# Attention in units of 128 queries by 4 heads, with plain query copies and four phases of block means

## What was changed

There are still 24 units, but each is 128 queries (two tiles of 64) by 4 heads (two pairs), in four phases of six units: a phase is one batch and one half of the heads. Keys are scaled by 1/8 once, by ScalarE, eight calls of 128x800, and the queries are then only copied, each half of the partitions by itself, into a tile whose other half was zeroed once. The padding columns are gone (120 columns instead of 128). The value tiles are twelve instead of eight, of the same size, filled in two loads of 96 x 256 each. The block means of each phase are eight products of 256 columns on TensorE, and the three summing steps of GpSimd are gone. The order of the loads is new. The small constant 1e-9 is added by a reduction over two columns instead of by a scalar addition. The rest of the kernel is as it was, but for the places in the loop at which weights and activations are split.

```diff
     QT = 64
-    UPB = S // QT
-    UNITS = B * UPB
+    TILES = 2
+    HP = PAIRS // 2
+    SUB = TILES * HP
+    UPP = S // (TILES * QT)
+    PHASES = 2 * B
+    UNITS = PHASES * UPP
     KEYS = QT + 2 * WIN
-    COLS = P
+    COLS = KEYS + NB
     KPAD = S + 2 * WIN
-    QPART = 3
-    QCOLS = S // QPART
-    RK, RV, RP = 4, 4, 3
-    VJ = 8
+    QPIECE = 2
+    QCOLS = S // QPIECE
+    HALF = DM // 2
+    RK, RP = 4, 3
+    RV = 2 * UPP
+    VJ, VA = 8, 2
     VP = S // VJ
-    assert KEYS + NB <= COLS and UNITS == 24
+    assert COLS == 120 and UNITS == 24 and UPP == 6
...
-        KSUM1_AT = {8: 0, 9: 1, 10: 2, 11: 3}
-        VSUM_AT = {13: 0, 14: 1, 15: 2}
-        MEANS1_AT, VM_DIRECT = 14, 2
+        IN_AT = {11: 0, 13: 1, 15: 2}
+        XSPLIT_AT = {14: 0, 16: 1, 18: 2, 20: 3}
+        OUT0_AT = 21
+        KSCALE_AT = {1: (0, 2), 2: (0, 3), 8: (1, 0), 9: (1, 1), 12: (1, 2), 13: (1, 3)}
+        MEANS_AT = {5: 1, 9: 2, 15: 3}
+        VM_DIRECT = (2, 1, 1, 1)
...
+            def share_means(h):
+                done, n = sum(VM_DIRECT[:h + 1]), VM_DIRECT[h]
+                sp.wait_ge(vm_sb, done)
+                if h >= 2:
+                    sp.wait_ge(av_done, (h - 1) * UPP)
+                first = h % 2 * UPP
+                src = vW[KEYS:COLS, first:first + 1, :, :].rearrange("p a j c -> p a (j c)")
+                dst = vW[KEYS:COLS, first + n:first + UPP, :, :].rearrange("p a j c -> p a (j c)")
+                sp.dma_start(dst, src.broadcast_to([NB, UPP - n, DM])).then_inc(vm_shared[h], 16)
...
             load_k(0, 0)
+            load_k(0, 1)
             load_q(0, 0)
-            for p in range(1, PAIRS):
-                load_k(0, p)
             load_natv(0)
-            for t in range(RV):
-                load_v(t)
+            for u in range(3):
+                load_v(u)
+            load_k(0, 2)
+            load_k(0, 3)
+            load_v(3)
+            load_natv(1)
+            load_v(4)
+            load_v(5)
             load_q(0, 1)
-            load_q(0, 2)
+            load_q(1, 0)
+            share_means(0)
+            for u in range(UPP, 2 * UPP):
+                load_v(u)
+            load_q(1, 1)
+            load_k(1, 0)
+            load_k(1, 1)
+            load_q(2, 0)
             sp.wait_ge(vm_done, 1)
-            load_natv(1)
-            load_v(RV)
-            for p in range(PAIRS):
-                load_k(1, p)
-            load_v(RV + 1)
-            load_q(1, 0)
-            load_v(RV + 2)
+            load_natv(2)
+            share_means(1)
+            for u in range(2 * UPP, 2 * UPP + 3):
+                load_v(u)
+            load_k(1, 2)
+            load_k(1, 3)
+            load_v(2 * UPP + 3)
             for c in range(STAGES):
...
                 if u >= RK:
                     pool.wait_ge(s_psum, u - RK + 1)
-                pool.tensor_copy(kW[:, r, :, 0:KEYS], kT[:, b, :, t * QT:t * QT + KEYS])
-                if b == 1 and t < RK:
+                if u >= 1:
+                    pool.wait_ge(kq_ready, u)
+                for j in range(TILES):
+                    lo = (t * TILES + j) * QT
+                    ins = pool.tensor_copy(kW[:, r, j * HP:(j + 1) * HP, 0:KEYS], kT[:, b, half * HP:(half + 1) * HP, lo:lo + KEYS])
+                ins.then_inc(k_copied, 1)
+                if u >= UPP and t < RK:
                     if t == 0:
-                        pool.wait_ge(ksum1_ready, PAIRS)
-                    pool.tensor_copy(kW[:, r, :, KEYS:KEYS + NB], ksum1[:, :, :])
+                        pool.wait_ge(ksum_done, h * HP + HP)
+                    for j in range(TILES):
+                        ins = pool.tensor_copy(kW[:, r, j * HP:(j + 1) * HP, KEYS:COLS], ksum[:, h, :, :])
+                    ins.then_inc(k_copied, 1)
+                extra = max(0, min(u + 1 - UPP, RK)) + max(0, min(u + 1 - 2 * UPP, RK)) + max(0, min(u + 1 - 3 * UPP, RK))
                 if u == 0:
-                    pool.wait_ge(cst_in, 32)
+                    pool.wait_ge(q_zero, 1)
                 for o in range(2):
-                    ins = pool.tensor_scalar(qb[:, r, :, o, :], qd[:, b, part, :, at:at + QT], own[:, o:o + 1], None, ALU.mult)
+                    own = slice(o * D, (o + 1) * D)
+                    if o == 1:
+                        pool.wait_ge(k_copied, u + 1 + extra)
+                    ins = pool.tensor_copy(qb[own, r, :, o, :].rearrange("p (j a) c -> p j a c", j=TILES),
+                                           qd[own, h, piece, :, at:at + TILES * QT].rearrange("p a (j c) -> p j a c", j=TILES))
                 ins.then_inc(kq_ready, 1)
...
-            def sum_values(step):
-                if step == 0:
-                    pool.wait_ge(natv_in[1], 16)
-                else:
-                    pool.wait_ge(vsum_step, step)
-                n = VJ >> (step + 1)
-                pool.tensor_tensor(natv[0:VP, 0:n, :], natv[0:VP, 0:n, :], natv[0:VP, n:2 * n, :], ALU.add)\
-                    .then_inc(vsum_step, 1)
-
...
+                for j in range(TILES):
+                    for a in range(HP):
+                        for o in range(2):
+                            at = (2 * a + o) * D
+                            ins = mm(OB[i % 2][o * D:(o + 1) * D, (a * TILES + j) * QT:(a * TILES + j + 1) * QT],
+                                     vW[0:COLS, i % RV, j, at:at + D],
+                                     probT[0:COLS, i % 2, j * HP + a, o * QT:(o + 1) * QT], True, True)
                 ins.then_inc(av_done, 1)
 
-            def means(parts, last):
-                for j in parts:
-                    ins = mm(VM[:, :], vavg[0:VP, :], natv[0:VP, j, :], j == 0, j == last)
+            def means(h, rows, last):
+                for j in rows:
+                    src = natv[0:VP, h % 2, j, :]
+                    ins = mm(VM[:, h % 2 * HALF:(h % 2 + 1) * HALF], vavg[0:VP, :], src, j == 0, j == last)
                 if j == last:
                     ins.then_inc(vm_done, 1)
...
-                    means(range(i * VJ // 2, (i + 1) * VJ // 2), VJ - 1)
-                if i == MEANS1_AT:
-                    pe.wait_ge(vsum_step, 3)
-                    pe.wait_ge(vm_sb, VM_DIRECT)
-                    means(range(1), 0)
+                    means(0, range(i * VJ // 2, (i + 1) * VJ // 2), VJ - 1)
+                if i in MEANS_AT:
+                    h = MEANS_AT[i]
+                    pe.wait_ge(natv_in[h % 2], h // 2 * 16 + 16)
+                    if h >= 2:
+                        pe.wait_ge(vm_sb, sum(VM_DIRECT[:h - 1]))
+                    means(h, range(VJ), VJ - 1)
...
+            def scale_k(b, p):
+                act.wait_ge(k_in[b][p], 16)
+                act.activation(kT[:, b, p, :], kT[:, b, p, :], ACT.Copy, scale=SCALE).then_inc(k_scaled, 1)
+
+            def place_means(h):
+                act.wait_ge(vm_done, h + 1)
+                src = VM[KEYS:COLS, h % 2 * HALF:(h % 2 + 1) * HALF].rearrange("p (a c) -> p a c", a=1)
+                for n in range(VM_DIRECT[h]):
...
             def add_eps(i):
                 dve.wait_ge(p_exp, i + 1)
-                dve.tensor_scalar(psum_e[:, i % RP, :], psum_r[:, i % RP, :], 1e-9, None, ALU.add).then_inc(p_eps, 1)
+                dve.tensor_reduce(psum_e[:, i % RP, :], psum_r[:, i % RP, :, :], AX.X, ALU.add).then_inc(p_eps, 1)
```

More of the change, by code:

```diff
@@ L71, in build_kernel @@
     PADIDX = 1 << 16
-    UPG = GRP // QT
+    GROUP_DONE = [UPP + GRP // P, 3 * UPP + 2 * GRP // P - UPP, UNITS]
+    assert GROUP_DONE == [10, 20, 24]
     RING = 4
@@ L216, in build_kernel @@
         q_mem = region(WIN_HI + 8 * KB, WIN_LO)
-        qd = q_mem("qd", [P, B, QPART, PAIRS, QCOLS], F32)
+        qd = q_mem("qd", [P, PHASES, QPIECE, HP, QCOLS], F32)
         v_mem = region(WIN_LO + 8 * KB, WOUT_HI)
-        natv = v_mem("natv", [P, VJ, DM], F32)
-        kW = v_mem("kW", [P, RK, PAIRS, COLS], F32)
+        natv = v_mem("natv", [P, 2, VJ, HALF], F32)
+        cst_bf = v_mem("cst_bf", [P, P + 4 * COLS], BF16)
+        probn = v_mem("probn", [P, 2, SUB, COLS], F32)
+        ksum = v_mem("ksum", [P, PHASES, HP, NB], F32)
         k_mem = region(WOUT_HI + 4 * KB, WOUT_LO)
         kT = k_mem("kT", [P, B, PAIRS, KPAD], F32)
[L223 to L227, removed]
+        nmax = k_mem("nmax", [P, RP, SUB], F32)
+        psum_r = k_mem("psum_r", [P, RP, SUB, 2], F32)
+        psum_e = k_mem("psum_e", [P, RP, SUB], F32)
+        rinv = k_mem("rinv", [P, RP, SUB], F32)
         a_mem = region(WOUT_LO + 4 * KB, XAT)
[L229 to L232, removed]
+        cst = a_mem("cst", [P, 2 * P + 4 * COLS], F32)
+        vW = a_mem("vW", [P, RV, TILES, HALF], F32)
         t_mem = region(TAIL, ARENA)
-        qb = t_mem("qb", [P, RK, PAIRS, 2, QT], F32)
-        probT = t_mem("probT", [P, 2, PAIRS, P], F32)
+        qb = t_mem("qb", [P, RK, SUB, 2, QT], F32)
+        probT = t_mem("probT", [P, 2, SUB, P], F32)
+        kw_mem = region(XAT + 2 * XGRP, XAT + 2 * XGRP + 8 * KB)
```

(170 more changed lines are left out.)

37 lines of the change are left out of this document (16 added, 21 removed).

## The computation

```python
# attention: q, k, v are (2, 8, 768, 64); block 32, window 16, 24 blocks
k_sum = k.reshape(B, H, 24, 32, D).max(axis=3)
v_sum = v.reshape(B, H, 24, 32, D).mean(axis=3)
local = where(abs(i - j) < 16, q @ k.T / 8, -1e9)
blocks = q @ k_sum.T / 8 + log(32)
a = exp(concat([local, blocks]) - max);  a /= a.sum(-1) + 1e-9
x = a @ concat([v, v_sum])                 # to 1536 tokens x 512
# then an MLP:        h = x @ w_in (512 x 2048); g = elu(h); x = g @ w_out
# then 8 experts, one per token (argmax of x @ w_gate):
#   out = gate * sigmoid(x @ w_ogate) * (relu(x @ w1[e]) @ w2[e])
```

## Baseline

| what | before |
|---|---|
| time, median of 3 runs (lowest, highest) | 627.51 us (624.58, 627.89) |
| the profiled execution's own time | 626.38 us |
| its span in the profile | 624.2 us |
| PE, PEld busy | 547.9 us (88%), 448.0 us (72%) |
| DVE, ACT, POOL busy | 269.0, 257.1, 124.8 us (43%, 41%, 20%) |
| mean granted TensorE clock | 0.953 of full speed |
| chain that ended last, by engine | PE 76%, DMA 7%, DVE 6%, issue 3%, POOL 3%, ACT 3% |

### Profiler output for the unedited kernel

One profiled execution on the slowest core, in us unless ns is written; L12 is line 12 of the kernel. 1 busy time (PEld: TensorE's weight loads), 2 busy tenths in 40 slices (PEclk: granted clock), 3 DMA queues, 4 the chain that ended last, 5 costly groups with the idle time before them and its releaser, 6 DMA issues.

```text
span 624.2 us, 9566 instructions
## 1 busy us (share of the span) xinstructions
PE 547.9 (88%) x2919; PEld 448.0 (72%) x2920; DVE 269.0 (43%) x527; ACT 257.1 (41%) x550; POOL 124.8 (20%) x153
## 2 busy tenths in 40 slices
PE   1986598799999999999999998319999999999993
PEld 1575486588888888888888886217788887788872
DVE  3276976344552323432223334727511228862210
ACT  1375376455553333433432335107312228752211
POOL 3674998000000000020000020210211211121001
PEclk9998699899999999999999999658999999999998
DMA  8597023223320000200000330339711117901000
GB/s 271 146 302 203 0 71 112 67 74 97 102 68 1 1 0 1 47 23 0 1 1 0 65 138 1 68 91 394 294 36 35 50 50 236 352 24 51 21 17 22
DMA packets 23297, 55.12 MB, mean 88 GB/s; under 512 B 3535, under 2 KB 3663, under 8 KB 23072
## 3 DMA queue, kind: packets, MB, share of 16 engines
q1 hardware_dynamic: 19744, 46.89, 24.1%
q0 software_dynamic: 3072, 7.15, 3.8%
q10 hardware_dynamic: 448, 0.66, 0.4%
HBM read 48.07 MB, written 7.14 MB: 88 GB/s over the span
## 4 chain that ended last, share of the span: by engine, by line
PE 76%; DMA 7%; DVE 6%; issue 3%; POOL 3%; ACT 3%; SPq 1%; ACTq 0%; DVEq 0%; POOLq 0%
PE bank L553 72%; DMA natv<-in_v 2%; PE bank L737 2%; DMA vW<-in_v 1%; DMA vW<-vW 1%; ACT bank L818 1%; POOL natv L454 1%; DMA estage<-in_w 1%; POOL qb L445 1%; PE bank L718 1%; DVE wexp L987 1%; PE bank L661 1%; DVE nmax L997 1%; DVE psum_e L1002 1%; DMA xg<-x_rows,gidx 1%
## 5 line engine op out<-in xcount | busy, mean ns | idle before, releaser
L553 PE MATMUL bank<-x_hl,win_hi 128*128 128x512 f32 x384 | 118.4, 390 | 0.0
L1161 DVE SCALAR_TENSOR_TENSOR hexp<-hexp,bank 128x512 f32<-128x512 f32 x48 | 33.0, 688 | 145.4 <-ACT hexp L903 145.4
L553 PEld LDWEIGHTS bank<-x_hl,win_hi 128*128 128x128 f32 x384 | 71.9, 188 | 15.0
L901 ACT ACTIVATE hexp<-bank 128x512 f32<-128x512 f32 x48 | 28.7, 598 | 129.2 <-PE bank L553 125.2
L553 PE MATMUL bank<-wout_hi,g_hi 128*128 128x512 f32 x192 | 76.8, 400 | 4.8 <-DVE g_lo L987 4.8
L553 PE MATMUL bank<-wexp,xs_hi 128*128 (+1 forms) x240 | 77.8, 406 | 3.3 <-DVE xs_lo L987 1.4
L553 PE MATMUL bank<-wout_hi,g_lo 128*128 128x512 f32 x192 | 75.5, 393 | 0.0
L553 PE MATMUL bank<-wout_lo,g_hi 128*128 128x512 f32 x192 | 75.3, 392 | 0.0
L553 PE MATMUL bank<-x_hl,win_lo 128*128 128x512 f32 x192 | 74.8, 389 | 0.0
L513 POOL DMA_INDIRECT token_of_place<-tok_id,place x12 | 12.1, 1008 | 285.8 <-DVE place L1125 283.1
L553 PE MATMUL bank<-wexp,hs_hi 128*128 x240 | 58.6, 396 | 1.8 <-ACT hs_hi L811 1.8
(11 more groups left out here) (154 smaller groups left out, 843.9 us busy)
## 6 DMA issues: line engine op xcount, KB each, us to landing
estage<-in_w SPq DMA_DIRECT2D x40, 512.0 KB, 6.5
vW<-in_v SPq DMA_DIRECT2D x24, 192.0 KB, 8.7
stage<-in_w_in SPq DMA_DIRECT2D x16, 256.0 KB, 2.9
stage<-in_w_out SPq DMA_DIRECT2D x16, 256.0 KB, 2.6
kT<-in_k SPq DMA_DIRECT2D x8, 400.0 KB, 6.8
x_rows<-xrow SPq DMA_DIRECT2D x3, 1026.0 KB
qd<-in_q SPq DMA_DIRECT2D x6, 512.0 KB, 8.3
natv<-in_v SPq DMA_DIRECT2D x2, 1536.0 KB, 11.5
```

The costliest lines, as they stand in the source:

```text
L553: return pe.matmul(o, l, r, start=start, stop=stop, skip_group_check=True)
L901: act.activation(hexp[:, F % 2, :], HB[F % 2][:, :], ACT.Relu, scale=-1.0).then_inc(h_neg, 1)
L1161: dve.scalar_tensor_tensor(out=hexp[:, F % 2, :], in0=hexp[:, F % 2, :], scalar=-1.0, in1=HB[F % 2][:, :], op0=ALU.add, op1=ALU.max).then_ ...
```

## Measured

Run time went down by 2.6%.

The kernel after takes 610.08 us, median of 4 runs (608.65 to 614.61), against 626.53 us of the kernel before (624.58 to 627.89): a ratio of 0.9742 with a 95% interval of 0.9706 to 0.9779, that is 16.2 us less (0.0258 x 626.5). Its runs lie further apart than those of before: 6 us from the fastest to the slowest, against 3.3.

The account below looks back on a forecast made before the run. The prediction took attention to be bound by the wait for block means, then by GpSimd between 60 and 80 us; 14 + 11 - 8 - 2 = 15 us gained gave 611 us, range 600 to 621 us.

Parts of the forecast that it names:

- The middle: Attention between 60 and 80 us, where GpSimd holds TensorE back: 11 of the lost 12.6 us counted as gained.
- The start: Wait for the block means at the start of attention: pipeline full at about 24 us instead of 38, 14 us gained.
- The further means: Three further phases of block means on an already full TensorE: 10 us lost, less 2 us for the product that goes.
- VectorE behind GpSimd: A smaller wait of VectorE behind GpSimd may give 2 us more, on top of the summed 15 us.
- The scaling of keys: Scaling of keys in ScalarE may show 2 us in all, counted against the gain.
- The end: End of attention passes straight to a TensorE busy from there on, so all of the 15 us should reach the end.

## Afterwards

### Why the prediction was right, and which of its terms were not

The forecast was 611 us (600 to 621), and the median is 610.08 us, a gain of 16.2 us where 15 were summed. The total is right, but two of its terms were wrong in size, 14 us against 5.6 and 11 against 16.8, and nearly cancelled each other. That the total came so close is in part luck.

**The main cause.** Before the change, GpSimd set the pace of the second half of attention. From 55.8 to about 100 us it worked without a gap: two multiplications of 0.92 us per unit for the queries, one copy of the keys, and in between seven splits of weights and activations at 1.26 us and three summing steps of 8.1 us in all. Four units, 7 to 11, took 27.6 us there instead of the 9.8 that TensorE needs (4 x 2.45), and the granted clock fell to 0.50, the lower of its two levels (1.2 GHz), for the window from 70 to 80 us. TensorE stood idle behind GpSimd for 9.7 us there, and part of the rest went to work at the lower clock (a unit's eight score products took 1.91 instead of 1.05 us). With the sums moved to TensorE, plain query copies without the factor 1/8 and the reduction in place of the scalar addition, all in the kernel before and without the new units, TensorE's wait for GpSimd fell from 9.7 to 1.7 us and the time by 11.5 us, 71% of the whole gain (by the 95% intervals anything from half to all; in the one trace 8.1 of 17.3 us). One by one the three gave 6.8, 6.7 and 4.4 us, 17.9 together. They do not add up. They shorten the same wait, and with the sums moved, or the copies plain, VectorE's longest addition also fell from 9.19 to 1.8 and 1.7 us, so the single gains may hold parts of each other. What the new units and the new loads are worth, each by itself, was not measured.

**The middle: 11 us were forecast, 16.8 came.** The cause was named rightly, but it is not all of it. Only the 20 us of the two worst windows were counted, those from 60 to 80 us. The window ahead of them had 54 of TensorE's instructions instead of 120; the three together did the work of 11.9 us in 30, so 18 us were lost and not 12.6. There GpSimd first stood idle for 8.8 us, until VectorE had the key maxima of the second batch. That idle time stood in the groups of the kernel before, beside GpSimd's copy of the maxima. With the three edits above, the four units took 20.3 us, 7.3 less, though eight products of 7.0 us stood among them where one of 2.1 us had stood. The rest came with the new units: the batch boundary passed in 2.6 instead of 6.0 us, and no means in these four units.

**The start: 14 us were forecast, 5.6 came.** This is the step that failed. The prediction took 38 us as the time at which the pipeline was full, because the chain of waits ended a 9.2 us DMA of the shared means there. But the first two units had their means without that DMA. The output of unit 0 was copied at 34.9 us, and TensorE waited only 0.9 us for that DMA. The chain gives the length of each piece, not what its removal is worth: the next wait stands close behind. In the kernel after, the first output is copied at 29.4 us, and TensorE waits 3.4 us on the way for the queries of unit 3. With that load put earlier the first output came only 0.8 us sooner, or 2.1 us counted from the first scores, and TensorE waited 2.1 us behind ScalarE's scaling of keys instead. Even the 5.6 us are those of one trace: with the scalar addition put back and the same loads, the first output came at 32.9 us.

**The further means: 10 us were forecast against the change, 9.8 came.** A unit takes 5.7 us where eight products stand in it, and 2.45 us otherwise: 3.26 us, three times. All the gain of the start and more went there. With 5.6 and 16.8 us on the other side that leaves 12.6 of the 17.3 us of the traces. The other 4.7 us, which no term had, came in the remaining units: those behind unit 11 took 2.6 us less and those ahead of unit 7 took 2.1 us less, means left out.

**VectorE behind GpSimd: 2 us were forecast.** With the reduction alone the kernel before took 4.4 us less, with a 95% interval of 2.8 to 6.0; put back to the scalar addition, the loop of the kernel after took 1.3 us more in the trace, 0.6 of them beside a late load. The 9.19 us of the longest addition looked like the cause of the middle and were not: without them the stretch of four units kept its length (27.35 against 27.61 us), since GpSimd was no earlier.

**The scaling of keys: 2 us were forecast.** The chain of waits of the kernel after has two of its pieces, at 56.85 and 59.46 us, of 0.76 us each, 1.5 us. No run took the scaling out of the kernel after.

**The end.** That all of it would reach the end was right: 510.2 us from the start of the last output copy to the end, in both traces.

### What to carry to other kernels

Measure a pipelined loop by one instruction that occurs once per unit: its starts show at once where units are late, where busy shares and chains show only who was busy. Price a piece of the chain by the idle time of the engine that waited for it (here 0.9 us for a piece of 9.2 us), since the next wait can be close behind. Relieve an engine that is busy without a gap, and on whose products others wait, before a single very long instruction elsewhere: here taking out that instruction gave 4.4 us, and both together gave 11.5.

### What was unexpected of the hardware

In the kernel before, an addition on 128x4 numbers took 9.19 us on VectorE while GpSimd ran without a gap, and 0.16 us where GpSimd was idle (all four from 47 to 56 us). The reduction that took its place, on 128x8 numbers, was never held: 150 to 163 ns for all 24. The Trainium skill, in "SBUF — State Buffer", section "SBUF: two separate sides", says that VectorE in a two-port mode and GpSimd take a shared pair of ports as an exclusive lock, for one whole instruction, and that the other blocks. That the addition is such an instruction is read here from its holds. In the kernel before with plain query copies the trace agrees: the additions of 1.53 and 1.70 us, begun at 61.98 and 65.68 us, ended at 63.51 and 67.38 us, 0.03 us behind the ends of two of GpSimd's sums (58.96 + 4.52 and 65.00 + 2.35). The 9.19 us of the kernel before are longer than any one instruction of GpSimd there (4.53 us); the measurement decides, and it says that the hold can go on over several of them. In that kernel GpSimd had no gap in the stretch, and in the one with plain copies it waits for its own completions; that this decides how long the hold lasts is a reading, which no run took apart. The lack of gaps is not enough for a long hold: with only the sums moved to TensorE GpSimd was busy for 10.00 of the 10 us from 60 to 70, and VectorE's longest addition took 1.76 us.
